# Moving two VectorE calls per chunk to ScalarE and folding a constant into one operation, in a convolution with two gated products

## The edit

The convolution's tap 0 of chunks 1 to 15 is an activation on ScalarE (`first_tap`) and no longer on VectorE. The sum of the two halves of x1's tail, written twice by VectorE before, is written once, and ScalarE copies it to the other 64 partitions (`double_x1_tail`). The square on ScalarE is scaled by the root of |b1|, which VectorE works out once in eleven small operations (`root_denominator`), so that the denominator with its 1.0 + eps is one VectorE operation; the logarithm takes no bias, the product becomes a `tensor_tensor`, and `raise_denominator` of the last pairs is gone. The calls of all engines stand in another order; of these reorderings only pieces are shown.

```diff
@@ sync, double_tail
                 sp.wait_ge(conv_step, (chunk + 1) * taps)
+                after(sp, x1_tail_low, chunk - 1)
@@ scalar
+            def first_tap(chunk):
+                if is_chunk(chunk):
+                    act.wait_ge(x_in, 16 * (chunk + 1))
+                    act.wait_ge(x0_main_low, chunk)
+                    after(act, tail_in, 64 * (chunk - 1))
...
+                    nc.scalar.activation(conv[:], x_raw[:, :, 0:HALF], ACT.Copy,
+                                         scale=tap_w[:, 0:1]).then_inc(conv_step, 1)
+            def double_x1_tail(i):
+                if is_chunk(i - 1):
+                    act.wait_ge(x1_tail_summed, 2 * i - 1)
+                    nc.scalar.activation(tail_twice[tail:P], tail_twice[0:tail], ACT.Copy).then_inc(x1_tail_summed, 1)
@@ square
-                    nc.scalar.activation(h, h, ACT.Square).then_inc(square_done, 1)
+                    nc.scalar.activation(h, h, ACT.Square, scale=root_b[:]).then_inc(square_done, 1)
@@ scalar, chunk(i), a piece
+                copy_x1_part(i)
                 log(i, 0, 0)
-                copy_x1_part(i)
                 sigmoid_table()
+                round_x1_main(i)
+                first_tap(i + 1)
                 sigmoid(i, 0, 0)
                 sigmoid(i, 0, 1)
-                round_x1_main(i)
+                double_x1_tail(i)
+                round_x1_tail(i)
                 sigmoid(i, 0, 2)
-                round_x1_tail(i)
@@ vector, conv_tap
-                    if tap == 0:
...
-                        nc.vector.tensor_scalar(conv[:], shifted, tap_w[:, 0:1], None, ALU.mult).then_inc(conv_step, 1)
@@ sum_x1_tail
-                    for copy in range(2):
-                        nc.vector.tensor_tensor(tail_twice[copy * tail:(copy + 1) * tail], acc1_tail[tail:P],
-                                                tail_part[tail:P], ALU.add).then_inc(x1_tail_summed, 1)
+                    nc.vector.tensor_tensor(tail_twice[0:tail], acc1_tail[tail:P], tail_part[tail:P],
+                                            ALU.add).then_inc(x1_tail_summed, 1)
@@ denominator
-                    nc.vector.scalar_tensor_tensor(den, pair_banks(i, w, p), abs_b[:, 1:2], ring(seed, j),
-                                                   ALU.mult, ALU.add).then_inc(denom_done, 1)
+                    nc.vector.scalar_tensor_tensor(den, ring(seed, j), 1.0 + RATIONAL_EPS, pair_banks(i, w, p),
+                                                   ALU.add, ALU.add).then_inc(denom_done, 1)
@@ product
-                    nc.vector.scalar_tensor_tensor(den, den, 1.0 + RATIONAL_EPS,
-                                                   ring(frac_high, j, 2, HIGH_RING).bitcast(F32),
-                                                   ALU.add, ALU.mult).then_inc(product_done, 1)
+                    nc.vector.tensor_tensor(den, den, ring(frac_high, j, 2, HIGH_RING).bitcast(F32),
+                                            ALU.mult).then_inc(product_done, 1)
@@ tensor, chunk(i), a piece
             def chunk(i):
-                down_fraction(i - 1, 2, 1)
                 down_gated(i - 1, 3, 0)
                 down_gated(i - 1, 3, 1)
                 down_gated(i - 1, 3, 2)
+                down_fraction(i - 1, 2, 1)
                 up_gate(i, 0, 0)
                 up_gate(i, 0, 1)
+                up_val(i, 0, 0)
                 up_gate(i, 0, 2)
-                up_val(i, 0, 0)
                 up_val(i, 0, 1)
+                up_h(i, 1, 0)
                 up_val(i, 0, 2)
-                up_h(i, 1, 0)
```

More of the change, by code:

```diff
@@ L9 @@
 F32R = mybir.dt.float32r
+U32 = mybir.dt.uint32
 ALU = mybir.AluOpType
@@ L35 @@
 WARM_UPS = 5
+ROOT_ROUNDS = 3
+ROOT_STEPS = 2 + 3 * ROOT_ROUNDS
+ROOT_GUESS = 0x1FBD1DF5
 UP_TILES = H_TILES + 2 * G_TILES
@@ L586, in _ @@
             up_gate(0, 3, 0)
+            down_gated(0, 1, 2)
             up_gate(0, 3, 1)
-            down_gated(0, 1, 2)
+            down_gated(0, 2, 0)
+            up_val(0, 3, 0)
+            down_gated(0, 2, 1)
+            up_val(0, 3, 1)
             up_gate(0, 3, 2)
-            up_val(0, 3, 0)
-            up_val(0, 3, 1)
-            down_gated(0, 2, 0)
             up_val(0, 3, 2)
-            down_gated(0, 2, 1)
             down_gated(0, 2, 2)
             down_gated(0, 3, 0)
+            down_gated(0, 3, 1)
             up_gate(1, 0, 0)
-            down_gated(0, 3, 1)
+            up_val(1, 0, 0)
             down_gated(0, 3, 2)
             up_gate(1, 0, 1)
+            up_val(1, 0, 1)
             up_gate(1, 0, 2)
-            up_val(1, 0, 0)
-            up_val(1, 0, 1)
             up_val(1, 0, 2)
@@ L758, in round_weights @@
                 round_weights_tail(name, n)
+            def first_tap(chunk):
[3 more added lines that the diff above has]
+                    after(act, tail_in, 64 * (chunk - 1))
+                    if isinstance(chunk, int) and chunk == 1:
+                        act.wait_ge(soft_dve, 6)
+                        act.wait_ge(tail0_copied, 4)
+                    nc.scalar.activation(conv[:], x_raw[:, :, 0:HALF], ACT.Copy,
+                                         scale=tap_w[:, 0:1]).then_inc(conv_step, 1)
             def round_x0_main(i):
@@ L770, in round_x0_tail @@
                 if is_chunk(i):
+                    if isinstance(i, int) and i == 0:
+                        act.wait_ge(tail0_copied, 4)
                     after(act, tail_in, 64 * i)
@@ L858, in square @@
                     h = pair_banks(i, w, p)
-                    nc.scalar.activation(h, h, ACT.Square).then_inc(square_done, 1)
+                    if isinstance(count, int) and count == 1:
+                        act.wait_ge(root_step, ROOT_STEPS)
+                    nc.scalar.activation(h, h, ACT.Square, scale=root_b[:]).then_inc(square_done, 1)
             def log(i, w, p):
@@ L864, in log @@
                     act.wait_ge(denom_done, count)
[L865 to L878, removed]
+                    nc.scalar.activation(ring(seed, j), ring(denom, j), ACT.Ln).then_inc(log_done, 1)
             def log_table():
@@ L896, in _ @@
             load_piece(act, "out1", 0)
-            round_weights("val", 0)
             sigmoid_table()
             round_x0_main(0)
-            act.wait_ge(conv0_tail_done, 1)
-            double_first_tail(nc.scalar.copy, 0)
-            act.wait_ge(tail0_copied, 4)
+            round_weights("val", 0)
+            double_first_tail(act, nc.scalar.copy, 0)
             round_x0_tail(0)
@@ L926, in _ @@
             round_weights_tail("in", 0)
+            round_gated(0, 2, 0)
             sigmoid(0, 2, 2)
-            round_gated(0, 2, 0)
+            round_gated(0, 2, 1)
             round_weights_main("in", 1)
+            sigmoid(0, 3, 0)
             round_weights_tail("in", 1)
-            round_gated(0, 2, 1)
-            sigmoid(0, 3, 0)
+            sigmoid(0, 3, 1)
             round_gated(0, 2, 2)
-            sigmoid(0, 3, 1)
             round_weights_main("out2", 0)
+            round_gated(0, 3, 0)
+            round_gated(0, 3, 1)
             sigmoid(0, 3, 2)
-            round_gated(0, 3, 0)
+            round_x0_main(1)
             round_x0_tail(1)
-            round_x0_main(1)
-            round_gated(0, 3, 1)
             round_gated(0, 3, 2)
             round_weights_tail("out2", 0)
+            sigmoid(1, 0, 0)
+            first_tap(2)
             copy_x1_part(1)
             round_x1_main(1)
-            sigmoid(1, 0, 0)
+            sigmoid(1, 0, 1)
+            double_x1_tail(1)
             round_x1_tail(1)
-            sigmoid(1, 0, 1)
+            round_gated(1, 0, 0)
             sigmoid(1, 0, 2)
-            round_gated(1, 0, 0)
             round_gated(1, 0, 1)
+            magnitude(1, 1, 0)
+            slope(1, 1, 0)
+            sigmoid(1, 1, 0)
             round_gated(1, 0, 2)
-            slope(1, 1, 0)
-            magnitude(1, 1, 0)
-            sigmoid(1, 1, 0)
             sigmoid(1, 1, 1)
@@ L957, in _ @@
             square(1, 1, 0)
-            round_gated(1, 1, 0)
+            log_table()
+            log(1, 1, 0)
+            exp(1, 1, 0)
+            slope(1, 1, 1)
             magnitude(1, 1, 1)
-            slope(1, 1, 1)
             slope(1, 2, 0)
             magnitude(1, 2, 0)
+            round_gated(1, 1, 0)
+            square(1, 1, 1)
             round_gated(1, 1, 1)
-            square(1, 1, 1)
             round_gated(1, 1, 2)
-            log_table()
-            log(1, 1, 0)
+            square(1, 2, 0)
             log(1, 1, 1)
-            exp(1, 1, 0)
             exp(1, 1, 1)
@@ L973, in _ @@
             sigmoid(1, 2, 1)
-            square(1, 2, 0)
+            magnitude(1, 2, 1)
             sigmoid(1, 2, 2)
+            slope(1, 2, 1)
+            log_table()
             round_gated(1, 2, 0)
-            log_table()
             log(1, 2, 0)
@@ L1061, in chunk @@
                 log_table()
+                log(i, 2, 0)
+                exp(i, 2, 0)
```

(131 more changed lines are left out.)

204 lines of the change are left out of this document (97 added, 107 removed).

## The computation

```python
# convolution: 7 taps per head, weights by softmax, causal; x is (2, 4096, 192)
w = softmax(weight)                                  # (8 heads, 7 taps)
out = np.einsum('hk,bskhg->bshg', w, x_unf)
# first product, d_ff = 1536; x has 8192 rows of 192
x = (sigmoid(x @ w_gate) * (x @ w_val)) @ w_out
# second product, d_ff = 2048
h = x @ w_in
P = a[0] + a[1] * h + a[2] * h**2 + a[3] * h**3
Q = 1.0 + np.abs(b[0]) * np.abs(h) + np.abs(b[1]) * h**2
out = (P / (Q + 1e-06)) @ w_out2
```

## Baseline

| | |
|---|---|
| time, median of 3 runs | 1298.23 us (1298.22 to 1298.29) |
| the profiled execution's own time | 1298.82 us |
| its span | 1296.8 us |
| granted TensorE clock | 0.997 of full speed |
| TensorE busy | 1249.4 us, 96% |
| VectorE busy | 1240.6 us, 96% |
| ScalarE busy | 1101.5 us, 85% |
| GpSimd busy | 656.2 us, 51% |
| ScalarE, copy of PSUM to SBUF, 128x512 (x1 high) | 604 ns each |
| ScalarE, adding 1.0 + eps to a denominator, 128x1024 | 1050 ns each, six of them |

### Its profile

How to read it: one execution, slowest core, us unless ns; L and a number is a source line. 1 busy time by engine, 2 the same in 40 slices (tenths; PEclk the granted TensorE clock), 3 DMA queues, 4 the chain that set the end, 5 groups by cost and what they waited for, 6 DMA issues and landing times. The chain is left out here.

```text
span 1296.8 us, 16898 instructions
## 1 busy us (share of the span) xinstructions
PE 1249.4 (96%) x5452; PEld 1011.5 (78%) x5452; DVE 1240.6 (96%) x1188; ACT 1101.5 (85%) x1281; POOL 656.2 (51%) x340
## 2 busy tenths in 40 slices
PE   8989999999999999999999999999999999999888
PEld 6777788887878878888887878888888887878642
DVE  7879999999999999999999999999999999999997
ACT  6588888988988988898988988888898988989784
POOL 2525455455455546455555455545455545554442
PEclk9999999999999999999999999999999999999899
DMA  9000000000100000000000100000000000000100
GB/s 230 23 1 21 1 13 21 10 24 0 33 0 12 21 8 25 0 16 17 12 21 0 33 0 12 21 8 25 0 18 14 12 21 0 20 1 13 37 13 12
DMA packets 17592, 24.84 MB, mean 19 GB/s; under 512 B 2336, under 2 KB 11680, under 8 KB 17568
## 3 DMA queue, kind: packets, MB, share of 16 engines
q1 hardware_dynamic: 15648, 22.47, 6.2%
q10 hardware_dynamic: 1920, 2.07, 0.7%
HBM read 14.31 MB, written 6.29 MB: 16 GB/s over the span
## 5 line engine op out<-in xcount | busy, mean ns | idle before, releaser
L1180 POOL TENSOR_TENSOR frac_low<-denom,seed 128x1024 fp32r<-128x1024 f32 x121 | 357.5, 2955 | 521.0 <-DVE denom L1434 521.0
L1171 POOL TENSOR_TENSOR gated_low<-gated,gated_high 128x512 fp32r<-128x512 f32 x192 | 263.0, 1386 | 75.0 <-ACT gated_high L821 75.0
L419 PE MATMUL up_ps<-x_high,up_high 128*128 128x512 f32 x637 | 253.5, 398 | 22.4 <-DVE denom L1361 9.3
L420 PE MATMUL up_ps<-x_high,up_low 128*128 128x512 f32 x637 | 241.9, 380 | 0.0
L421 PE MATMUL up_ps<-x_low,up_high 128*128 128x512 f32 x637 | 241.9, 380 | 0.0
L422 PE MATMUL up_ps<-x_tail_high,up_tail 128*128 128x512 f32 x637 | 241.9, 380 | 0.0
L423 PE MATMUL up_ps<-x_tail_low,up_tail 128*128 128x512 f32 x637 | 241.7, 379 | 0.0
L832 ACT ACTIVATE seed<-up_ps,coef 128x1024 f32<-128x1024 f32 x128 | 142.2, 1111 | 50.3 <-POOL frac_low L1180 30.0
L419 PEld LDWEIGHTS up_ps<-x_high,up_high 128*128 128x128 f32 x637 | 120.3, 189 | 79.3 <-DVE denom L1361 41.6
L1371 DVE TENSOR_TENSOR numer<-up_ps,numer 128x1024 f32<-128x1024 f32 x128 | 156.1, 1219 | 24.2 <-ACT seed L832 18.8
L859 ACT ACTIVATE up_ps<-up_ps 128x1024 f32<-128x1024 f32 x128 | 129.3, 1010 | 56.6 <-DVE numer L1379 51.2
(11 more groups left out here) (117 smaller groups left out, 2303.1 us busy)
## 6 DMA issues: line engine op xcount, KB each, us to landing
x_raw<-x_chunks SPq DMA_DIRECT2D x16, 393.0 KB, 3.1
out_chunks<-out_main SPq DMA_DIRECT2D x16, 256.0 KB, 2.0
tail_twice<-conv SPq DMA_DIRECT2D x60, 64.0 KB, 2.0
out_chunks<-tail_part SPq DMA_DIRECT2D x16, 128.0 KB, 2.3
numer<-w_out SPq DMA_DIRECT2D x1, 1536.0 KB, 9.5
seed<-w_out ACTq DMA_DIRECT2D x1, 1152.0 KB, 13.6
denom<-w_in SPq DMA_DIRECT2D x2, 512.0 KB, 4.7
gated<-w_out SPq DMA_DIRECT2D x4, 192.0 KB, 3.0
```

The lines of the kernel that those rows point to most:

```text
L419: nc.tensor.matmul(acc, up_high[:, cols], alternate(x["high"][:]), start=True, stop=False)
L420: nc.tensor.matmul(acc, up_low[:, cols], alternate(x["high"][:]), start=False, stop=False)
L1171: nc.gpsimd.tensor_tensor(gated_low[:, b], gated[:, b], gated_high[:, b], ALU.subtract).then_inc(gated_low_done, 1)
L1180: nc.gpsimd.tensor_tensor(ring(frac_low, j, 2, LOW_RING), ring(denom, j), ring(seed, j), ALU.mult).then_inc(frac_low_done, 1)
```

## Measured

The kernel now needs 1.4% less time.

| | before | after the change |
|---|---|---|
| time, median | 1298.22 us (1297.51 to 1298.29) | 1280.46 us (1278.99 to 1280.56) |
| ratio to before | | 0.9862, 95% interval 0.9845 to 0.9879 |
| profiled execution: its own time, span | 1298.82, 1296.8 us | 1280.39, 1278.5 us |
| busy: TensorE, VectorE, ScalarE, GpSimd | 1249.4, 1240.6, 1101.5, 656.2 us | 1231.7, 1220.7, 1127.8, 693.1 us |

A forecast was written before the change was run, and what follows sets the result against it. The prediction took VectorE to bound the loop, with TensorE's limit 1.9 us below the new period. From 1298.2 us it took 25 for 14 chunks and 2 for start and end: 1271 us, 8 in 10 between 1262 and 1284.

The forecast's parts named there:

- the loop's term: Looped chunks: of 2.07 us a chunk saved on VectorE, 1.8 us kept over 14 chunks, 25 us in all.
- the term for start and end: First and last chunks together, less filled, where the order decides: 2 us gained, VectorE's root operations taken off.
- VectorE bounds the stage: Loop, 230 to 1150 us: VectorE works 76.0 of each 77.4 us period; TensorE's 73.4 us hides 4 us of waiting.
- The terms on VectorE: Per chunk: first tap 1.01 us, one x1 tail sum 0.69, eight plain products 0.37; denominator unchanged at 1277 ns; 2.07 saved.
- ScalarE has room: Loop: ScalarE, busy 808 of 920 us, has room for a 0.85 us tap and a 0.6 us copy a chunk.
- The strongest way to the other side: First tap before the sigmoids and tail crossings delay first gates: 2.5 us lost per chunk, about 1304 us; slower had 0.04.

## Looking back

### Why the prediction came out as it did

The time, 1280.5 us, lies between the forecast's bounds of 1262 and 1284, and the side was right. The sum, 1271, was 9.5 us too low, and its parts were wrong in opposite ways. That the time is inside the range is partly luck: the loop's term was 17 us too high (25 forecast, 8.0 measured in fourteen periods), the term for start and end 8 too low (2 forecast, 10.3 measured), and the two cancel by half. A period here is one chunk in the loop, from one start of VectorE's low part of x1 to the next.

**The main cause of the measured outcome.** The gain is made by the operations and the order together, and by neither alone. With the new operations in the old order the kernel took 1313.4 us, with the old operations in the new order 1297.0, with both 1280.5, against 1298.2 before. The order alone shortened the first 135 us of the kernel by 8.0 us and made the loop slower (78.02 us a period instead of 77.62); in that order the one-operation denominator is worth 6.1 us and the two moves to ScalarE 10.5. Each was measured with the moved calls at one place only.

**"VectorE bounds the stage", so most of its saving should be kept (1.8 us a chunk, 25 us in 14).** This is the step that failed. The saving itself was real: VectorE's work in a looped period fell by 2.3 us. The period fell by 0.48, from 77.62 to 77.14, 5.7 us over twelve periods and 8.0 with the one ahead of them and the one behind. The 98% of busy time on two engines hid a ring of waits: TensorE's 73.4 us of stream plus 3.7 us in which it is held, at a few places. Two kernels show it that take the same 1.55 us a period from VectorE, by cutting two taps to 8 of 256 columns. With taps 4 and 5, where TensorE streams by itself, the period fell by 0.11 us and the time by 3.1; with taps 2 and 3, in the 20 us in which TensorE follows VectorE, the period fell by 1.19 and the time by 17.4. The busy times by stretch, from which the forecast worked, can't tell these places apart.

**The terms on VectorE.** The forecast had 1.01 and 0.69 us for the tap and the sum, which holds. It had 0.37 us a chunk for the products, and nothing for the denominators. It was the other way round: the median product took 1217 ns before and 1218 after, since its mean of 1265 held waits beside GpSimd, while each denominator fell from 1276 to 1212 in the median, 0.5 us a chunk.

**ScalarE has room.** By busy time it has. Its new tap took 0.93 us for the 0.85 forecast, its copy 0.63 for 0.6; but the forecast put nothing for the squares, and with their scale in a one-column tensor they rose from 1010 to 1083 ns, 0.6 us a chunk. By place it needn't have room: with the tap and the copy ahead of the slopes in the old order, VectorE waited 31.0 us in 920 us for ScalarE's magnitudes (12.6 before), and the kernel was 15 us slower than before. The strongest way to the other side that the forecast named, a loss of 2.5 us a chunk behind ScalarE's new work and 1304 us, was the right danger. What kept it off was the new order, in which VectorE's first numerator of a chunk starts 7.3 us after the low part of x1, as early as before (7.5), and not 9.2. Which of the reordered calls does that wasn't tried.

**Start and end.** For these the forecast had 2 us. The first 135 us gave 8.6 us, and what follows the sixteenth start of VectorE's low part of x1 gave 1.7. The old operations in the new order, too, took 8.0 us less up to there, so nearly all of the start's gain is the order's. The diff's many reordered lines of the first chunks were passed over, though VectorE was busy for only 28.4 of the first 35 us before, and TensorE for 34.3 of the 40 between 80 and 120 us (38.7 after).

**Waits beside GpSimd.** The taps' mean rose from 1092 to 1301 ns. In the trace a VectorE operation with both inputs in SBUF that starts during a GpSimd operation takes up to 1.1 us more: a tap of 24 elements took 1.18 and 1.27 us there, and 0.23 elsewhere. The Trainium skill, "SBUF — State Buffer", section "SBUF: two separate sides", says that the shared port pair is an exclusive lock which the first holds for its whole instruction, two SBUF inputs against a GpSimd operation that reads SBUF among its cases. The trace agrees: taps that start 1.23 and 1.14 us before the GpSimd operation ends take 1.05 and 0.95 us more, and the short tap's extra in the same places is the same, 1.0 us. But it isn't where the gain went: moving both long taps to places free of GpSimd made them 1.0 us each and the kernel 7.3 us slower. One tap had filled a wait for ScalarE, the other's wait went to the next operation, and the moved tap came ahead of numerators and denominators for which TensorE waits: its matmuls waited for denominators 18.7 us in 920 instead of 6.8.

### What to carry to other kernels

Where two engines are both busy for 98% of a loop, its period may be a ring that passes through them in turn, as it was here; read the chain of waits of one period, mark the stretches by engine, and count a saving only where it stands in its engine's stretch. Price an operation by its median in the trace, not by its mean, when another engine can hold it up. And an order of calls is tuned for its durations: new operations in the old order can be slower than the kernel before, so test the two together and apart.

### What the runs showed of the hardware

The VectorE operation with two tensors and a scalar takes 1276 ns (median, 128x1024 float32) with the scalar read from a tensor of one column per partition, and 1212 to 1220 with the scalar as a constant in the instruction: the denominator before and after (1276 and 1212), the product before (1217, constant) and the step to the inverse (mean 1220, constant) against the whole fraction before (mean 1282, column) and the cubic step (mean 1277, column). The denominator's inputs changed places as well, but the product and the inverse, with all inputs in SBUF, have the short time too. So 64 ns a call, 0.5 us a chunk, came from a constant in place of a column, which hadn't been expected.

ScalarE paid about as much for the opposite step: its square of 128x1024 in PSUM took 1010 to 1012 ns without a scale in the two kernels that have it so, and 1081 to 1086 with the scale in a tensor of one column in the six others.
